# Where the values of a head pair are pooled on TensorE, and where VectorE copies them: a change of place inside a fixed order of work

## The chip, the cores and the metric

The kernel runs on one core of a Trainium2 chip. The metric is the device time of one execution in microseconds (us), as the median of several executions. The engines have names here as in the profile: PE is TensorE (matrix multiplications, with PEld its loading of weights), ACT is ScalarE, DVE is VectorE, POOL is GpSimd, SP is SyncE, whose queue issues the DMAs. Each engine runs its own list of instructions in order; a wait on a semaphore holds up everything behind it on that engine.

## The reference: what is computed

Attention in two parts, summed, and then two gated feed-forward layers. With 4 batches, 8 heads, 576 tokens and 64 values a head:

```
q_d, k_d, v_d = mean over groups of 4 tokens         # 144 pooled tokens
out_up    = repeat(softmax(scale * q_d k_d^T) v_d, 4)
mask      = |i - j| < 4
out_local = softmax(where(mask, scale * q k^T, -1e9)) v
x = out_up + out_local                               # 2304 tokens x 512
x = (sigmoid(x Wg1) * (x Wv1)) Wo1                   # 512 -> 1536 -> 512
x = (g * sigmoid(g) * (x Wv2)) Wo2,  g = x Wg2
```

## The kernel before

**Stages.** The attention goes over 16 units; a unit is one batch and a pair of heads (64 + 64 = 128 partitions). Behind it come the feed-forward layers, ten tiles of 512 or 384 tokens, in which every product is made of three matmuls (a number is split into a high and a low part). The first tile's first steps are woven into the attention's last ones.

**A unit.** The local attention works on five query blocks of 116 tokens, each against a window of 122 keys; the first four blocks ("full") and the fifth with the pooled attention ("rest") are handled apart. For unit u:

- `scores_full` and `scores_rest` (PE): scores of the blocks and of the pooled tokens into PSUM, over a mask.
- `top_full`, `top_rest`, `negate` (DVE): row maxima, times the negative scale.
- `exps_full`, `exps_rest` (ACT): exponentials with row sums.
- `add_eps`, `invert`, `norm_local`, `norm_pooled` (DVE): the division by the sums.
- `turn_full`, `turn_rest` (PE) with `take_full`, `take_rest` (ACT): transposes and their copies to SBUF.
- `weigh_full`, `weigh_rest` (PE): products with V; `weigh_rest` holds the fifth block and the pooled part.
- `gather_v` (PE, line 747): sums of groups of four V rows, as six matmuls with a constant 0/1 matrix; `take_v` (DVE, line 533) copies them out of PSUM to `v_sum`, which `weigh_rest` of the same unit reads.
- `copy_pooled`, `combine` (DVE, lines 538 and 549): the pooled result is repeated and added to the local one; SP stores it, and behind that store issues the loads of V and of Q and K four units on.
- `pool_qk` (POOL, lines 301, 303, 305): three additions that pool Q and K, started by the landing of their load.

**The order.** It is written out by hand, engine by engine, with the units overlapped. In one turn of PE's loop (`unit(h, i)`, unit u) stand: `scores_full(u+1)`, `gather_v(u-1)`, `weigh_full(u-1)`, `turn_rest(u-1)`, `scores_rest(u+1)`, `turn_full(u)`, `weigh_rest(u-1)`. The first turn has no `gather_v` or `weigh`; the last two units are finished inside the first feed-forward tile (`if start:`, lines 850 to 864), around `first_high` and `first_low`. ACT's turn is `take_full(u-1)`, `exps_rest(u)`, `take_rest(u-1)`, `exps_full(u+1)`. DVE's turn is `unit` (lines 555 to 577). A Python name `before` in these functions says whether there is a unit u-1.

**Waits.** `scores_full(u+1)` overwrites the PSUM bank that `exps_full(u)` reads, and waits for it. `gather_v` and `weigh_full` write banks that `combine` of the unit before reads, and wait for it (`combined`). `exps_full` waits for `negate`. After the attention, ACT splits the first weights (`split_hi`, line 385) and the first x, POOL makes the low parts (`split_lo`, and line 326), and `first_low` (lines 811, 812) waits for these.

Of the kernel before, what the change touches and what calls it, by code (L numbers as in the profile page):

```python
# [25 lines left out]
UNITS = BATCH * DC  # L26
# [7 lines left out]
AHEAD = 4  # L34
# [35 lines left out]
def local_group(head, blk):  # L70
    return FULL * head + blk if blk < FULL else LA + head
# [6 lines left out]
def build(nc, qk_t, v_win, constants, weights, out):  # L78
    with ExitStack() as ctx:
# [3 lines left out]
        def sem(name):  # L83
            return ctx.enter_context(nc.semaphore(name))
# [56 lines left out]
        v_pooled = sem("v_pooled")  # L141
# [11 lines left out]
        combined = sem("combined")  # L153
# [28 lines left out]
        def gathered(n):  # L182
            return ps[0:QT, OUT_BANK[1], 256 + P * n:256 + P * (n + 1)]
# [295 lines left out]
        def _(dve):  # L479
# [49 lines left out]
            def take_v(u, par):  # L529
                dve.wait_ge(v_gathered, u + 1)  # L530
                if not isinstance(u, int) or u > 1:
                    dve.wait_ge(weighed, 2 * (u - 1))
                nc.vector.tensor_copy(v_sum[:, par].rearrange("p n d -> p (n d)"),
                                      ps[0:QT, OUT_BANK[1], 256:256 + 2 * P]).then_inc(v_pooled, 1)
# [6 lines left out]
            def combine(u, h, par):  # L541

                dve.wait_ge(pooled_copied, u + 1)
                if not isinstance(h, int) or h > 0:

                    dve.wait_ge(x_stored[par], 16 * h)
                for bank, a, b in ((OUT_BANK[0], 0, SPLIT), (OUT_BANK[1], SPLIT, SEQ)):
                    n = (b - a) // POOLED
                    done = nc.vector.tensor_tensor(
                        x_out[:, par, a:b].rearrange("p (s r) -> p s r", r=POOLED),  # L550
                        ps[:, bank, 0:b - a].rearrange("p (s r) -> p s r", r=POOLED),
                        pooled_out[:, a // POOLED:b // POOLED].unsqueeze(2).to_broadcast([P, n, POOLED]), ALU.add)
                done.then_inc(combined, 1)

            def unit(u, h, par, before=True, after=True):


                n, pn = u + 1, 1 - par
                add_eps(u, False, par)
                invert(u, False, par)  # L560
                norm_local(u, 0, FULL, par)
                norm_local(u, FULL, LA, par)
                if before:
                    take_v(u - 1, pn)
                if after:
                    top_full(n, pn)
                    negate(n, False, pn)
                add_eps(u, True, par)
                invert(u, True, par)
                norm_local(u, LA, LG, par)  # L570
                norm_pooled(u, par)
                if after:
                    top_rest(n, pn)
                    negate(n, True, pn)
                if before:
                    copy_pooled(u - 1)
                    combine(u - 1, h - 1 + par, pn)

            def x_split_lo(g, c):
                dve.wait_ge(x_hi_done, DC * g + c + 1)  # L580
# [19 lines left out]
            with dve.Fori(1, UNITS // 2 - 1) as h:  # L600
# [6 lines left out]
            slot = w_slot[1].rearrange("p s m c n -> p s (m c n)")  # L607
            nc.vector.tensor_tensor(slot[:, 1, :], w_raw[:, 1, :], slot[:, 0, :].bitcast(F32),
                                    ALU.subtract).then_inc(w_lo_done, 1)
            take_v(UNITS - 1, 1)  # L610
            copy_pooled(UNITS - 1)
            combine(UNITS - 1, UNITS // 2 - 1, 1)

# [44 lines left out]
        def _(pe):  # L658
# [38 lines left out]
            def turn_full(u, par):  # L697

                for head in range(2):
                    pe.wait_ge(normed, 4 * u + head + 1)  # L700

                    if not isinstance(u, int) or u > 0:
                        pe.wait_ge(pt_ready, 4 * u + head - 1)
                    for blk in range(FULL):
                        last = nc.tensor.transpose(ps[0:KB, TURN_BANK[head], QB * blk:QB * (blk + 1)],
                                                   p_loc[:, par, local_group(head, blk), :], ident[0:QB, 0:QB])
                    last.then_inc(turned, 1)
# [32 lines left out]
            def gather_v(h, i):  # L740
                u, slot, rounds = AHEAD * h + i, i % AHEAD, h + i // AHEAD
                pe.wait_ge(v_in[slot], 16 * (rounds + 1))
                if not isinstance(u, int) or u > 0:
                    pe.wait_ge(combined, u)
                for n in range(2):
                    for w, blk in enumerate(POOL_BLOCKS[n]):
                        last = nc.tensor.matmul(gathered(n), gather[:, n, w, :], vw_in[0:KB, slot, blk, :],  # L747
                                                start=(w == 0), stop=(w == 2))
                last.then_inc(v_gathered, 1)

            def weigh_rest(h, i):
                u, slot, par = AHEAD * h + i, i % AHEAD, i % 2
                pe.wait_ge(pt_ready, 4 * (u + 1))
                pe.wait_ge(v_pooled, u + 1)
                for a in range(2):
                    nc.tensor.matmul(ps[HD * a:HD * (a + 1), OUT_BANK[1], 0:QB - LAST_SKIP],
                                     vw_in[0:KB, slot, FULL, HD * a:HD * (a + 1)],
                                     pt_loc[:, local_group(a, FULL), LAST_SKIP:QB], start=True, stop=True)
                for n in range(2):
                    for a in range(2):  # L760
                        last = nc.tensor.matmul(ps[HD * a:HD * (a + 1), OUT_BANK[1], SEQ - SPLIT:SEQ - SPLIT + SD],
                                                v_sum[:, par, n, HD * a:HD * (a + 1)], pt_pool[:, 2 * a:2 * a + 2, n, :],
                                                start=(n == 0), stop=(n == 1))
                last.then_inc(weighed, 1)

            def unit(h, i, before=True):

                u, par = AHEAD * h + i, i % 2
                scores_full(h, i + 1)
                if before:  # L770
                    gather_v(h, i - 1)
                    weigh_full(h, i - 1)
                    turn_rest(u - 1, 1 - par)
                scores_rest(h, i + 1)
                turn_full(u, par)
                if before:
                    weigh_rest(h, i - 1)

# [14 lines left out]
            def tile(g, n, w_first=None, start=False, end=False):  # L793
# [56 lines left out]
                if start:  # L850

                    u, h = UNITS - 1, ROUNDS - 1
                    gather_v(h, AHEAD - 2)
                    weigh_full(h, AHEAD - 2)
                    turn_rest(u - 1, 0)
                    turn_full(u, 1)
                    weigh_rest(h, AHEAD - 2)
                    pe.wait_ge(expd, 2 * UNITS)
                    first_high()
                    gather_v(h, AHEAD - 1)  # L860
                    weigh_full(h, AHEAD - 1)
                    turn_rest(u, 1)
                    first_low()
                    weigh_rest(h, AHEAD - 1)
# [76 lines left out]
```

## Time and profile before

| | |
|---|---|
| Time, median of 3 runs | 1054.57 us (1053.72 to 1054.65) |
| Profiled execution, its time | 1054.82 us |
| Its span (first to last instruction) | 1053.0 us |
| Busy: PE / PEld / DVE / ACT / POOL | 1030.1 / 898.0 / 347.1 / 311.2 / 128.9 us |
| Mean granted clock of PE | 0.987 |
| Attention, with the first steps of tile 0 | the first 165 us or so |

A row of the timeline reads: start, duration, engine, line of the kernel and operation, output and inputs, shapes, number of instructions, and in brackets the idle time of the engine ahead of it with the instruction that ended it. The trace counts each of these matmuls of 32-bit numbers twice, so the six of `gather_v` are twelve there. The ends of matmuls are modelled: the next row on PE may begin some hundredths of a us before such an end. In a row of the waits stand: who waited (engine, output, line), for whom, the total in us, how many times, the longest.

### The profile page before, as it was taken

How to read it: one execution, taken by the hardware profiler on the slowest of the kernel's cores; microseconds unless marked ns; L12 is line 12 of the kernel's file. 1: busy time of each engine (PE TensorE's matmuls, PEld its weight loads, DVE VectorE, ACT ScalarE, POOL GpSimd, SP SyncE). 2: the span in 40 equal slices, each digit the busy share in tenths (PEclk: the TensorE clock that was granted, in tenths of full speed). 3: DMA queues.
4: the chain of work that ended last, by engine and by line, in shares of the span. 5: the costliest groups of instructions: out<-in, count | busy, mean ns of one | idle time of the engine just before them, and what ended most of it. 6: DMA issues, size and time to landing. Idle time of an engine off the chain costs nothing.

```text
span 1053.0 us, 14289 instructions
## 1 busy us (share of the span) xinstructions
PE 1030.1 (98%) x5766; PEld 898.0 (85%) x5766; DVE 347.1 (33%) x636; ACT 311.2 (30%) x856; POOL 128.9 (12%) x79
## 2 busy tenths in 40 slices
PE   7999979999999999999999999999999999999998
PEld 5777768888888888899999988888888888999998
DVE  4888852112111311131221332232224222323222
ACT  4778873232111211121233421121112111212111
POOL 4233244330000000000015520000000000000000
PEclk6999999999999999999999999999999999999999
DMA  4344533211100200020043330010002000200000
GB/s 186 118 159 139 174 137 142 95 56 43 37 1 1 70 0 0 0 70 1 1 159 120 120 100 1 1 51 30 1 1 70 0 0 0 70 1 1 32 1 31
DMA packets 21163, 58.35 MB, mean 55 GB/s; under 512 B 1536, under 2 KB 5632, under 8 KB 21120
## 3 DMA queue, kind: packets, MB, share of 16 engines
q1 hardware_dynamic: 21120, 57.75, 16.1%
q8 instruction: 30, 0.49, 0.2%
q14 instruction: 13, 0.11, 0.0%
HBM read 43.59 MB, written 14.16 MB: 55 GB/s over the span
## 4 chain that ended last, share of the span: by engine, by line
PE 92%; ACT 5%; POOL 1%; DVE 1%; issue 1%; DMA 0%; ACTq 0%; SPq 0%; DVEq 0%
PE ps L822 19%; PE ps L823 19%; PE ps L824 19%; PE ps L841 9%; PE ps L842 9%; PE ps L843 9%; ACT p_loc L342 4%; PE ps L747 2%; PE ps L671 2%; PE ps L735 1%; PE ps L665 1%; ACT pt_pool L379 1%; POOL x_lo L326 1%; PE ps L714 0%; DMA consts<-in_constants 0%
## 5 line engine op out<-in xcount | busy, mean ns | idle before, releaser
L822 PE MATMUL ps<-x_hi,w_slot 128*128 128x512 f32 (+1 forms) x952 | 350.1, 368 | 1.8 <-DVE x_lo L582 1.8
L824 PE MATMUL ps<-x_hi,w_slot 128*128 128x512 f32 (+1 forms) x952 | 350.0, 368 | 0.0
L823 PE MATMUL ps<-x_lo,w_slot 128*128 128x512 f32 (+1 forms) x952 | 349.8, 367 | 0.0
L627 DVE TENSOR_TENSOR prod<-ps,sig 128x512 f32<-128x512 f32 (+1 forms) x120 | 76.6, 638 | 380.3 <-PE ps L824 365.7
L822 PEld LDWEIGHTS ps<-x_hi,w_slot 128*128 128x128 f32 x952 | 179.1, 188 | 24.8 <-DVE x_lo L582 2.2
L824 PEld LDWEIGHTS ps<-x_hi,w_slot 128*128 128x128 f32 x952 | 179.0, 188 | 22.4
L823 PEld LDWEIGHTS ps<-x_lo,w_slot 128*128 128x128 f32 x952 | 179.1, 188 | 22.0
L841 PE MATMUL ps<-h_hi,w_slot 128*128 128x512 f32 (+1 forms) x480 | 176.4, 368 | 0.0
L843 PE MATMUL ps<-h_hi,w_slot 128*128 128x512 f32 (+1 forms) x480 | 176.2, 367 | 0.0
L842 PE MATMUL ps<-h_lo,w_slot 128*128 128x512 f32 (+1 forms) x480 | 176.2, 367 | 0.0
L430 ACT ACTIVATE sig<-ps 128x512 f32<-128x512 f32 (+1 forms) x120 | 66.7, 555 | 360.9 <-PE ps L824 357.8
L440 ACT ACTIVATE h_hi<-prod 128x512 fp32r<-128x512 f32 (+1 forms) x120 | 70.7, 589 | 295.4 <-DVE prod L627 294.6
L311 POOL TENSOR_TENSOR w_slot<-w_raw,w_slot 128x1536 fp32r<-128x1536 f32 x23 | 80.4, 3494 | 411.8 <-ACT w_slot L385 411.8
L631 DVE TENSOR_TENSOR h_lo<-prod,h_hi 128x512 fp32r<-128x512 f32 (+1 forms) x120 | 76.9, 641 | 73.7 <-ACT h_hi L440 73.2
L621 DVE TENSOR_TENSOR sig<-ps,sig 128x512 f32<-128x512 f32 (+1 forms) x60 | 38.3, 638 | 190.1 <-ACT sig L430 190.1
L841 PEld LDWEIGHTS ps<-h_hi,w_slot 128*128 128x128 f32 x480 | 90.1, 188 | 11.7 <-DVE h_lo L631 0.2
L843 PEld LDWEIGHTS ps<-h_hi,w_slot 128*128 128x128 f32 x480 | 90.1, 188 | 11.3
L842 PEld LDWEIGHTS ps<-h_lo,w_slot 128*128 128x128 f32 x480 | 90.1, 188 | 11.1
L342 ACT ACTIVATE p_loc<-ps,bias 116x122 f32<-116x122 f32 x128 | 44.0, 374 | 5.8 <-DVE bias L503 5.8
L385 ACT ACTIVATE w_slot<-w_raw 128x1536 fp32r<-128x1536 f32 x24 | 35.4, 1476 | 4.0 <-DMA w_raw<-in_weights 4.0
L342 ACT ACTIVATION_READ_ACCUMULATOR p_loc<-ps,bias 116x1 f32 x128 | 28.2, 220 | 0.0
L521 DVE TENSOR_TENSOR p_loc<-p_loc,inv 116x488 f32<-116x488 f32 (+1 forms) x48 | 27.4, 598 | 1.1
(76 smaller groups left out, 603.7 us busy)
## 6 DMA issues: line engine op xcount, KB each, us to landing
w_raw<-in_weights SPq DMA_DIRECT2D x24, 768.0 KB, 4.3
qk_in<-in_qk_t SPq DMA_DIRECT2D x16, 576.0 KB, 4.3
x_raw<-activations SPq DMA_DIRECT2D x6, 1024.0 KB, 7.0
vw_in<-in_v_win SPq DMA_DIRECT2D x16, 320.0 KB, 3.2
activations<-x_out SPq DMA_DIRECT2D x16, 288.0 KB, 2.1
activations<-y_out SPq DMA_DIRECT2D x3, 1024.0 KB, 5.1
x_raw<-activations SPq DMA_DIRECT2D x4, 768.0 KB, 6.7
out<-y_out SPq DMA_DIRECT2D x3, 1024.0 KB, 5.1
```

The source lines that it names most:

```text
L311: nc.gpsimd.tensor_tensor(slot[:, 1, :], w_raw[:, B % 2, :], slot[:, 0, :].bitcast(F32), ALU.subtract).then_inc(w_lo_done, 1)
L342: last = nc.scalar.activation(p_loc[:, par, n, :], s[:, blk, :], ACT.Exp, bias=bias[:, par, n:n + 1], scale=SCALE, accum_out=total[:, par, ...
L430: nc.scalar.activation(sig[:, 0:n], ps[:, GV_BANKS[f % 2][0], 0:n], ACT.Sigmoid).then_inc(sig_done, 1)
L440: nc.scalar.activation(h_hi[:, f % 2, 0:n], prod[:, f % 2, 0:n], ACT.Copy).then_inc(h_hi_done, 1)
L627: nc.vector.tensor_tensor(prod[:, f % 2, 0:n], value, sig[:, 0:n], ALU.mult).then_inc(prod_done, 1)
L631: nc.vector.tensor_tensor(h_lo[:, f % 2, 0:n], prod[:, f % 2, 0:n], h_hi[:, f % 2, 0:n].bitcast(F32), ALU.subtract).then_inc(h_lo_done, 1)
L822: nc.tensor.matmul(ps[:, bank, 0:n], w[:, 0, :], x_hi[:, c, 0:n], start=(c == 0), stop=False)
L823: nc.tensor.matmul(ps[:, bank, 0:n], w[:, 0, :], x_lo[:, c, 0:n], start=False, stop=False)
L824: last = nc.tensor.matmul(ps[:, bank, 0:n], w[:, 1, :], x_hi[:, c, 0:n], start=False, stop=(c == DC - 1))
L841: nc.tensor.matmul(dst, w[:, 0, :], h_hi[:, f % 2, 0:n], start=(f == 0), stop=False)
L842: nc.tensor.matmul(dst, w[:, 0, :], h_lo[:, f % 2, 0:n], start=False, stop=False)
L843: last = nc.tensor.matmul(dst, w[:, 1, :], h_hi[:, f % 2, 0:n], start=False, stop=(f == FB - 1))
```

## The change

`gather_v` and `take_v` go to other places; nothing is computed otherwise.

- On PE, `gather_v(u)` stands at the end of unit u's own turn, behind `turn_full(u)` and ahead of `weigh_rest(u-1)`. Before, it stood one turn later, behind `scores_full`. The first turn now has one; in the first tile, the last unit's comes ahead of `first_high` rather than behind it.
- On DVE, `take_v(u)` stands at the end of unit u's turn, behind `combine(u-1)`. Before, it stood one turn later, between `norm_local` and `top_full`.
- `gather_v` writes the place that `take_v` reads, so it now waits for `take_v` of the unit before (`v_pooled`); for the combination it waits one unit less far (`combined`, u - 1).

```
@@ DVE, unit
                 norm_local(u, FULL, LA, par)
-                if before:
-                    take_v(u - 1, pn)
                 if after:
                     top_full(n, pn)
...
                 if before:
                     copy_pooled(u - 1)
                     combine(u - 1, h - 1 + par, pn)
+                take_v(u, par)
...
-            take_v(UNITS - 1, 1)
             copy_pooled(UNITS - 1)
@@ PE, gather_v
                 if not isinstance(u, int) or u > 0:
-                    pe.wait_ge(combined, u)
+                    pe.wait_ge(v_pooled, u)
+                if not isinstance(u, int) or u > 1:
+                    pe.wait_ge(combined, u - 1)
@@ PE, unit
                 if before:
-                    gather_v(h, i - 1)
                     weigh_full(h, i - 1)
                     turn_rest(u - 1, 1 - par)
                 scores_rest(h, i + 1)
                 turn_full(u, par)
+                gather_v(h, i)
                 if before:
                     weigh_rest(h, i - 1)
@@ PE, first tile
-                    gather_v(h, AHEAD - 2)
                     weigh_full(h, AHEAD - 2)
                     turn_rest(u - 1, 0)
                     turn_full(u, 1)
+                    gather_v(h, AHEAD - 1)
                     weigh_rest(h, AHEAD - 2)
                     pe.wait_ge(expd, 2 * UNITS)
                     first_high()
-                    gather_v(h, AHEAD - 1)
                     weigh_full(h, AHEAD - 1)
```

How the instructions stand on the engines follows from that. PE, one whole turn (the first behind the loop), before; `ps` is PSUM, and by their lines the rows are `scores_full` (665, 671), `gather_v` (747), `weigh_full` (735), `turn_rest` (714, 721), `scores_rest` (683, 686, 692), `turn_full` (705) and `weigh_rest` (756, 761):

```order
L665 MATMUL ps<-mask_r,ident_r 116x488 x2
L671 MATMUL ps<-qk_in 116x122 x8
L747 MATMUL ps<-vw_in,consts 72x128 x6
L735 MATMUL ps<-pt_loc,vw_in 64x116 x8
L714 MATMUL ps<-consts,p_loc 122x116 x2
L721 MATMUL ps<-consts,p_pool 72x72 x8
L683 MATMUL ps<-mask_r,ident_r 116x122 x2
L686 MATMUL ps<-qk_in 116x122 x2
L692 MATMUL ps<-qk_sum 72x144 x4
L705 MATMUL ps<-consts,p_loc 122x116 x8
L756 MATMUL ps<-pt_loc,vw_in 64x112 x2
L761 MATMUL ps<-pt_pool,v_sum 64x144 x4
```

The same turn of PE with the change (lines ahead of `gather_v` have numbers lower by 2):

```order
L663 MATMUL ps<-mask_r,ident_r 116x488 x2
L669 MATMUL ps<-qk_in 116x122 x8
L733 MATMUL ps<-pt_loc,vw_in 64x116 x8
L712 MATMUL ps<-consts,p_loc 122x116 x2
L719 MATMUL ps<-consts,p_pool 72x72 x8
L681 MATMUL ps<-mask_r,ident_r 116x122 x2
L684 MATMUL ps<-qk_in 116x122 x2
L690 MATMUL ps<-qk_sum 72x144 x4
L703 MATMUL ps<-consts,p_loc 122x116 x8
L747 MATMUL ps<-vw_in,consts 72x128 x6
L756 MATMUL ps<-pt_loc,vw_in 64x112 x2
L761 MATMUL ps<-pt_pool,v_sum 64x144 x4
```

The six gathering matmuls went from the third place of the turn to the place ahead of `weigh_rest`; `weigh_full` now follows `scores_full`.

DVE, the end of one turn and the beginning of the next in the loop, before; 538 and 549 are `copy_pooled` and `combine`, 510 to 521 `add_eps`, `invert` and `norm_local`, 533 `take_v`, 484 `top_full`, and behind "waits" stand the semaphores that a row waits for:

```order
L538 COPY pooled_out<-ps 128x144 [waits weighed]
L549 TENSOR_TENSOR x_out<-ps,pooled_out 128x464 [waits pooled_copied]
L549 TENSOR_TENSOR x_out<-ps,pooled_out 128x112
L600 UNCONDITIONAL_BRANCH
L600 ISA
L510 SCALAR_TENSOR_TENSOR total_eps<-total,repeats 116x8 [waits expd]
L516 RECIPROCAL inv<-total_eps 116x8 [waits eps_added]
L521 TENSOR_TENSOR p_loc<-p_loc,inv 116x488 [waits inverted] x2
L532 ISA [waits v_gathered]
L533 COPY v_sum<-ps 72x256 [waits weighed]
L482 ISA
L484 TENSOR_REDUCE top<-ps 116x8 [waits scored]
```

The same stretch of DVE with the change:

```order
L538 COPY pooled_out<-ps 128x144 [waits weighed]
L549 TENSOR_TENSOR x_out<-ps,pooled_out 128x464 [waits pooled_copied]
L549 TENSOR_TENSOR x_out<-ps,pooled_out 128x112
L533 COPY v_sum<-ps 72x256 [waits weighed,v_gathered]
L599 UNCONDITIONAL_BRANCH
L599 ISA
L510 SCALAR_TENSOR_TENSOR total_eps<-total,repeats 116x8 [waits expd]
L516 RECIPROCAL inv<-total_eps 116x8 [waits eps_added]
L521 TENSOR_TENSOR p_loc<-p_loc,inv 116x488 [waits inverted] x2
L482 ISA
L484 TENSOR_REDUCE top<-ps 116x8 [waits scored]
```

The copy of the gathered values went from ahead of `top_full` to behind `combine`, and it is the next unit's: it copies what PE gathered in the same turn.

## Rows read from the trace of the kernel before

**Rows 1.** The page, chain of work that ended last: shares of the span.

```profile
PE 92%; ACT 5%; POOL 1%; DVE 1%; issue 1%; DMA 0%; ACTq 0%; SPq 0%; DVEq 0%
```

**Rows 2.** Waits from 156 us to the end: TensorE's own for data.

```profile
PE ps L822 <- DVE x_lo L582: 1.8, 1, 1.8
```

**Rows 3.** Waits from 0 to 165 us.

```profile
ACT pt_loc L374 <- PE ps L721: 29.0, 16, 4.1
...
PE ps L665 <- ACT p_loc L342: 9.6, 15, 2.4
```

**Rows 4.** Timeline of TensorE, one turn: start us, us, engine, line, operation.

```profile
65.06 0.70 PE L665 MATMUL ps<-mask_r,ident_r 116*116 116x488 f32 x2 [0.53 <-ACT p_loc L342]
...
66.71 1.53 PE L747 MATMUL ps<-vw_in,consts 122*72 122x128 f32 x12
68.17 1.01 PE L735 MATMUL ps<-pt_loc,vw_in 122*64 122x116 f32 x16
...
71.05 1.01 PE L705 MATMUL ps<-consts,p_loc 116*122 116x116 f32 x8
...
73.43 0.70 PE L665 MATMUL ps<-mask_r,ident_r 116*116 116x488 f32 x2 [0.53 <-ACT p_loc L342]
```

**Rows 5.** Timeline of VectorE, ScalarE and GpSimd beside that turn.

```profile
65.02 0.82 DVE L549 TENSOR_TENSOR x_out<-ps,pooled_out 128x464 f32<-128x464 f32 x2
...
66.19 1.63 DVE L521 TENSOR_TENSOR p_loc<-p_loc,inv 116x488 f32<-116x488 f32 x2
...
68.37 0.42 DVE L533 COPY v_sum<-ps 72x256 f32<-72x256 f32 x1 [0.55 <-PE ps L747]
68.71 1.16 DVE L484 TENSOR_REDUCE top<-ps 116x8 f32<-116x976 f32 x1
...
69.70 0.36 ACT L374 ACTIVATE pt_loc<-ps 122x232 f32<-122x232 f32 x1 [1.69 <-PE ps L721]
...
69.91 0.17 DVE L503 TENSOR_TENSOR bias<-top,neg_scale 116x8 f32<-116x8 f32 x1
...
70.54 0.36 ACT L342 ACTIVATE p_loc<-ps,bias 116x122 f32<-116x122 f32 x1
...
73.17 0.95 POOL L305 TENSOR_TENSOR qk_sum<-qk_sum,qk_in 128x288 f32<-128x288 f32 x1
...
74.53 1.24 DVE L521 TENSOR_TENSOR p_loc<-p_loc,inv 116x488 f32<-116x488 f32 x2
```

**Rows 6.** Timeline of VectorE: one `add_eps` at 124, then a turn without GpSimd's sums.

```profile
124.26 0.83 DVE L510 SCALAR_TENSOR_TENSOR total_eps<-total,repeats 116x8 f32<-116x8 f32 x1
...
131.98 0.82 DVE L549 TENSOR_TENSOR x_out<-ps,pooled_out 128x464 f32<-128x464 f32 x2
...
135.33 0.42 DVE L533 COPY v_sum<-ps 72x256 f32<-72x256 f32 x1 [0.94 <-PE ps L747]
...
139.91 0.31 DVE L538 COPY pooled_out<-ps 128x144 f32<-128x144 f32 x1 [0.28 <-PE ps L761]
...
140.25 0.82 DVE L549 TENSOR_TENSOR x_out<-ps,pooled_out 128x464 f32<-128x464 f32 x2
```

**Rows 7.** Timeline of TensorE and ScalarE at the end of the attention.

```profile
132.02 0.70 PE L665 MATMUL ps<-mask_r,ident_r 116*116 116x488 f32 x2 [0.53 <-ACT p_loc L342]
...
141.22 1.50 PE L747 MATMUL ps<-vw_in,consts 122*72 122x128 f32 x12 [1.36 <-DVE x_out L549]
...
145.02 1.49 ACT L385 ACTIVATE w_slot<-w_raw 128x1536 fp32r<-128x1536 f32 x1
...
156.53 0.79 PE L811 MATMUL ps<-x_lo,w_slot 128*128 128x512 f32 x1 [3.35 <-POOL x_lo L326]
```

**Rows 8.** Timeline of TensorE near the start: the first gather.

```profile
23.81 2.59 PE L747 MATMUL ps<-vw_in,consts 122*72 122x128 f32 x12
```

**Rows 9.** Busy time by stretch: PE, PEld, DVE, ACT, POOL, granted clock, DMA.

```profile
156.50:162.20 5.70, 5.67 (x13) 4.46 (x14) 0.00 (x0) 1.34 (x2) 3.40 (x1) 0.50 0.21 84
```

More of the change, by code:

```diff
@@ L562, in unit @@
                 norm_local(u, FULL, LA, par)
-                if before:
-                    take_v(u - 1, pn)
                 if after:
@@ L577, in unit @@
                     combine(u - 1, h - 1 + par, pn)
+                take_v(u, par)
             def x_split_lo(g, c):
@@ L609, in _ @@
                                     ALU.subtract).then_inc(w_lo_done, 1)
-            take_v(UNITS - 1, 1)
             copy_pooled(UNITS - 1)
@@ L743, in gather_v @@
                 if not isinstance(u, int) or u > 0:
-                    pe.wait_ge(combined, u)
+                    pe.wait_ge(v_pooled, u)
+                if not isinstance(u, int) or u > 1:
+                    pe.wait_ge(combined, u - 1)
                 for n in range(2):
@@ L770, in unit @@
                 if before:
-                    gather_v(h, i - 1)
                     weigh_full(h, i - 1)
@@ L775, in unit @@
                 turn_full(u, par)
+                gather_v(h, i)
                 if before:
@@ L852, in tile @@
                     u, h = UNITS - 1, ROUNDS - 1
-                    gather_v(h, AHEAD - 2)
                     weigh_full(h, AHEAD - 2)
@@ L856, in tile @@
                     turn_full(u, 1)
+                    gather_v(h, AHEAD - 1)
                     weigh_rest(h, AHEAD - 2)
@@ L859, in tile @@
                     first_high()
-                    gather_v(h, AHEAD - 1)
                     weigh_full(h, AHEAD - 1)
```

## The prediction, made before the changed kernel ran

> **What bounds the kernel now.** I read the chain of work that ended last first: TensorE holds 92% of it, ScalarE 5% [rows 1]. Then the waits behind 156 us: there TensorE waited for data once, 1.8 us [rows 2]. The two feed-forward layers are therefore TensorE's own work; the change doesn't touch them, and they keep their length. What it can move lies in the attention stage and in its last steps, up to about 160 us. The waits of that stage [rows 3]: TensorE waited 9.6 us in 15 pieces at `scores_full` for ScalarE's exponentials, the longest (2.4 us) ahead of the first pair's, where nothing else is there to do; 7.2 us are left in 14 pieces. ScalarE waited 29.0 us in 16 pieces for `turn_rest`.
>
> One turn of TensorE [rows 4] goes from 65.06 to 73.43 us, 8.37 us, of which it waited 0.53: its work is 7.84 us. Where the 0.53 come from [rows 4, 5]: `scores_full` at 65.06, the gather of V at 66.71, `weigh_full` at 68.17, `turn_rest` behind it; ScalarE stood idle for 1.69 us until it could copy what `turn_rest` wrote (69.70), began the next exponentials at 70.54, and TensorE began the next `scores_full` at 73.43, 2.89 us on. So the gather (68.17 - 66.71 = 1.46 us) stands inside a loop in which ScalarE waits for TensorE and TensorE then waits for ScalarE.
>
> **The change, part by part.** *TensorE.* The six gathering matmuls move from behind `scores_full` to behind `turn_full`; none is added, so the work of a turn stays 7.84 us. Counting from `scores_full`, `weigh_full` comes at 1.65 instead of 3.11 us, and ScalarE can begin its copies at 4.64 - 1.46 = 3.18 us; it is free at 69.70 - 1.69 - 65.06 = 2.95. Its copies take 0.84 (69.70 to 70.54), so from ScalarE's side the exponentials could begin at 4.02 instead of 5.48.
>
> *VectorE is next.* The exponentials need the negated maxima of `top_full`. In the new order `weigh_rest` comes behind the gather, so the chain that leads to them starts at the end of `weigh_rest`, one turn earlier: 0.05 to the pooled copy (`weigh_rest` ends at 132.02 + 7.84 = 139.86, the copy starts at 139.91), 0.34 to the combination [rows 6, 7], 1.17 from there to `norm_local` (65.02 to 66.19), 0.34 for `take_v`, now in between (68.37 to 68.71), 1.24 for `norm_local`, or 1.63 where GpSimd was busy, 1.20 for `top_full` (68.71 to 69.91), 0.22 for the negation and the hand-over (0.17 and 0.05), 2.89 for the exponentials: 7.45 us, or 7.84 with the longer `norm_local` [rows 5]. That lies beside one whole turn of TensorE, which takes 7.84. As long as the chain is no longer than a turn, TensorE doesn't wait for it; where it is longer, by a chain of C us, the turn becomes (7.84 + C) / 2, since the loop spans two turns.
>
> *VectorE's own load.* A turn without GpSimd's sums took 140.25 - 131.98 = 8.27 us with 0.94 and 0.28 idle [rows 6]: 7.05 us of work. That leaves 0.79 us in a turn of 7.84 for the time that GpSimd's sums hold VectorE up. In the turn at 65 us it was 8.37 - 0.55 - 7.05 = 0.77. The sums start from a load that SyncE issues behind the store of a combination, so they keep their distance from it: the last ends at 74.12, 8.28 us after the combination's end (65.84), which is 0.44 us into a turn of 7.84. There stands now `take_v`, which reads PSUM and took 0.34. So I expect the same 0.8 us of hold-up, at the edge of what fits, and nothing on the path.
>
> *Waits that are added or come forward.* `weigh_full` is the first now to wait for the combination of the pair before; all of TensorE's turn is queued behind it. The combination ends 0.05 + 0.34 + 0.82 = 1.21 us after `weigh_rest`, TensorE saw such an end 0.15 later (141.07 to 141.22 [rows 6, 7]), and `weigh_full` comes up at 1.65: 0.29 to spare. The gather's new wait, for `take_v` of the pair before, is met about 4 us ahead; its price lies between nothing (`weigh_full` with three waits began 0.07 before the modelled end of the work ahead of it) and the 0.05 of a hand-over, 0.6 us in 12 turns. Below nothing: at the end of a turn TensorE may save that 0.07 too, 0.9 us in 13. I take zero for both. `take_v` waits for nothing new behind the combination, except in the first turn, where it waits for the first gather with the next normalisation queued behind it; that is needed only after a whole `scores_full`, `weigh_full` and `turn_rest`, so it is free. The load of V is issued behind the combination four pairs earlier; the gather runs some 4 us sooner than it did, two turns after that load. No DMA, and nothing on SyncE or GpSimd, is moved.
>
> *The two ends.* In the first turn a gather is added, 2.59 us at the lower clock [rows 8], and at the end one leaves the path: TensorE's wait at 141.22 for the combination stays, but the gather of the last pair but one (1.50, less the overlap of 0.07) no longer stands between it and ScalarE's first weight split at 145.02, which starts GpSimd's splits and with them TensorE's restart at 156.53 [rows 7]. So as many gathers stand ahead of that split as before, and what goes is the waiting. The last pair's gather ran within the 3.35 us for which TensorE waited anyway before 156.53; now it delays the high parts of the first tile by about 1 us, inside the same wait.
>
> **The sum.** All 14 waits go: 7.2 us. For turns in which the chain and TensorE's work tie at 7.84 I give back 0.2. The profiled execution took 1054.82 us (span 1053.0), 0.25 above the median of 1054.57: 1054.82 - 7.0 = 1047.8, or 1047.6 as a median.
>
> **The rivals.** *GpSimd holds VectorE up for longer.* The order of VectorE changes under sums that come at a fixed time; if `add_eps` rather than `take_v` meets the last sum, it waits for it: such an operation took 0.83 us once [rows 6]. The chain becomes 7.45 + 0.83 = 8.28, the turn 8.06, and 12 turns give back 12 x 0.22 = 2.6: 1050. For it: `norm_local` was held up in the turn at 65 us; against it: in the turn at 74.53 it wasn't [rows 5].
>
> *Slower: VectorE becomes the bound.* If in every turn two operations with two SBUF inputs (`add_eps` and the second negation) are each held for 0.83, VectorE needs 7.05 + 1.66 = 8.71 us a turn; against 8.37 that is 12 x 0.34 = 4.1 more, less the 0.8 of the 7.2 that lies outside these 12 turns: 1057.9. It decides from about 1.6 us of hold-up a turn; 0.77 was seen. The Trainium skill's page "SBUF — State Buffer", section "Who interferes with whom", has the rule from which this would come: a VectorE instruction with two SBUF inputs and a GpSimd instruction that reads SBUF shut each other out for the whole instruction, whichever starts first. By that rule, 0.83 and 1.63 are such waits, as the rows show, and copies out of PSUM, `take_v` among them, are free of it.
>
> *No gain.* If the path came out at 8.9 us, or VectorE at about 8.37, by a hold-up between those two, the turn stays where it was: 1054.
>
> *The clock.* TensorE restarted at 156.53 after 3.35 us idle and ran 5.7 us at a granted clock of 0.50, 1.2 GHz [rows 7, 9]: half of it, 2.85 us, is lost. The idle stretch will be somewhat longer (about 4 us by the steps above), which changes nothing if the clock had fallen anyway, as it had. If the low level lasts twice as long, 1050.5; if it lasts half as long, 1046.2. At the start the level decides in the same way whether the added gather costs 2.59 or 1.53, and what follows it: about 1 us either way.
>
> **How the numbers follow.** My forecast 0.64 (1045.5 to 1049), longer hold-up 0.17 (1050), the clock 0.07 (1050.5), no gain 0.07 (1054), slower 0.05 (1057.9). The low end of the range is the forecast with the 0.9 of hand-overs and 1.4 of clock in its favour and a little more, 1044.8; the high end takes in the longer hold-up with 1 us of clock against it, 1051.2; the last two cases stay outside. A measurement of this kernel can tell about 0.2%, 2.1 us, from no change: faster 0.88, same 0.07, slower 0.05.
>
> **What would show it.** Right: turns of 7.8 to 7.9 us between `scores_full` and the next, hardly any wait of TensorE for the exponentials, ScalarE's wait for `turn_rest` down to some tenths of a us and a new short one for the negated maxima; ScalarE's first weight split about 7 us earlier than 145.02, and TensorE's restart as much earlier than 156.53. Wrong: turns over 8.0 with `add_eps` or the second negation lasting 0.5 us and more (VectorE), a wait of `weigh_full` for the combination, or a restart that comes 7 us earlier with a longer stage at 0.50 behind it.

## The result: about 10 us faster, some 3 us more than forecast

The changed kernel took 1044.48 us (median of 4 executions, 1039.91 to 1045.01) beside 1054.35 for the kernel before (4, 1053.72 to 1054.65): a ratio of 0.990, 95% interval 0.987 to 0.993. A second set gave 0.990 (0.988 to 0.993). The forecast was 1047.6, with 1044.8 as the low end.

| us | before | after | difference | forecast |
|---|---|---|---|---|
| Profiled execution (its span) | 1054.82 (1053.0) | 1045.01 (1043.2) | -9.81 | -7.0 |
| Start to the fourth `scores_full` | 31.58 | 30.28 | -1.30 | +0.6 |
| The 12 turns from there to the sixteenth `scores_full` | 100.44 | 93.51 | -6.93 | -6.2 |
| From there to `first_low` | 24.51 | 22.95 | -1.56 | -1.43 |
| `first_low` to the end | 896.47 | 896.46 | 0 | 0 |

The last column takes the forecast's sum apart. Its 7.2 us of waits are 12 x 0.53 = 6.36 in the 12 turns, of which it gave back 0.2, and 0.84 ahead of them; one gather (1.46 at the full clock) is added ahead of them, and one (1.43) goes behind them. That the last row agrees to 0.01 us is partly luck: in the traces of the experiments below that leave the end of the attention unfilled, `first_low` to the end took 893.5 to 896.3 us, according to TensorE's granted clock.

The page of after, chain of work that ended last, answers [rows 1]:

```profile
PE 92%; DVE 3%; ACT 2%; issue 1%; POOL 1%; DMA 0%; DVEq 0%; SPq 0%; ACTq 0%
```

ScalarE's share fell from 5% to 2%, and VectorE's rose from 1% to 3%: VectorE's chain stands now where ScalarE's wait stood. The waits of after from 0 to 155 us (us in total, times, longest) answer [rows 3]:

```profile
ACT p_loc L342 <- DVE bias L503: 14.2, 14, 3.4
...
ACT pt_loc L374 <- PE ps L719: 8.2, 16, 2.2
...
PE ps L663 <- ACT p_loc L342: 4.8, 5, 3.3
PE ps L811 <- POOL x_lo L326: 4.7, 1, 4.7
```

ScalarE's wait for `turn_rest` fell from 29.0 to 8.2 us, and a new one, for the negated maxima, took its place. TensorE's wait for the exponentials fell from 9.6 us in 15 pieces to 4.8 in 5; without the one ahead of the first pair's (2.36 before, 3.35 now) from 7.2 in 14 to 1.5 in 4.

One turn of TensorE after, its timeline, answers [rows 4]:

```profile
61.60 0.70 PE L663 MATMUL ps<-mask_r,ident_r 116*116 116x488 f32 x2
...
63.26 1.01 PE L733 MATMUL ps<-pt_loc,vw_in 122*64 122x116 f32 x16
...
66.14 1.01 PE L703 MATMUL ps<-consts,p_loc 116*122 116x116 f32 x8
66.98 1.48 PE L747 MATMUL ps<-vw_in,consts 122*72 122x128 f32 x12
68.39 0.41 PE L756 MATMUL ps<-pt_loc,vw_in 122*64 122x112 f32 x4
...
69.22 0.70 PE L663 MATMUL ps<-mask_r,ident_r 116*116 116x488 f32 x2
```

`weigh_full` follows `scores_full`, nothing waits, and the turn takes 69.22 - 61.60 = 7.62 us. Beside it, VectorE's and ScalarE's timelines answer [rows 5]:

```profile
63.21 0.15 DVE L510 SCALAR_TENSOR_TENSOR total_eps<-total,repeats 116x8 f32<-116x8 f32 x1
...
63.64 1.25 DVE L521 TENSOR_TENSOR p_loc<-p_loc,inv 116x488 f32<-116x488 f32 x2
...
64.78 0.36 ACT L374 ACTIVATE pt_loc<-ps 122x232 f32<-122x232 f32 x1 [0.26 <-PE ps L719]
...
66.20 0.36 ACT L342 ACTIVATE p_loc<-ps,bias 116x122 f32<-116x122 f32 x1 [0.47 <-DVE bias L503]
```

ScalarE waited 0.26 us for `turn_rest` instead of 1.69, and then 0.47 for VectorE's maxima. A turn in which VectorE was held is the one at 38 us; the timelines of VectorE, GpSimd and TensorE:

```profile
39.44 0.34 DVE L510 SCALAR_TENSOR_TENSOR total_eps<-total,repeats 116x8 f32<-116x8 f32 x1
...
40.05 1.84 DVE L521 TENSOR_TENSOR p_loc<-p_loc,inv 116x488 f32<-116x488 f32 x2
```

```profile
39.83 0.96 POOL L305 TENSOR_TENSOR qk_sum<-qk_sum,qk_in 128x288 f32<-128x288 f32 x1
```

```profile
46.12 0.70 PE L663 MATMUL ps<-mask_r,ident_r 116*116 116x488 f32 x2 [0.52 <-ACT p_loc L342]
```

`norm_local` took 1.84 us instead of 1.25 beside GpSimd's last sum; maxima and exponentials came later by that, and TensorE waited 0.52. The turn from 37.91 to 46.12 took 8.21. Of the 12 turns seven took 7.62 to 7.65, the others 7.84 to 8.21; the mean is 7.79.

The end of the attention after, TensorE, answers [rows 7]; below it the busy time by stretch (PE, PEld, DVE, ACT, POOL, granted clock of PE, DMA), which answers [rows 9]:

```profile
132.84 1.01 PE L733 MATMUL ps<-pt_loc,vw_in 122*64 122x116 f32 x16 [1.36 <-DVE x_out L549]
...
146.74 0.79 PE L811 MATMUL ps<-x_lo,w_slot 128*128 128x512 f32 x1 [4.71 <-POOL x_lo L326]
```

```profile
148.00:151.00 3.00, 3.00 (x8) 2.32 (x8) 0.00 (x0) 0.44 (x1) 2.12 (x1) 0.50 0.04 16
151.00:154.00 3.00, 3.00 (x19) 2.17 (x18) 0.00 (x0) 0.16 (x1) 0.00 (x0) 0.73 0.00 0
```

The wait of 1.36 for the combination is still there, but `weigh_full` rather than a gather stands behind it. `first_low` came 9.79 us earlier, after 4.71 us idle instead of 3.35, and behind it TensorE ran, as before, at half the clock, 1.2 GHz, for some 6 us.

The start, two rows of after and the row of before that tells them apart:

```profile
20.06 2.77 PE L747 MATMUL ps<-vw_in,consts 122*72 122x128 f32 x12
22.48 0.88 PE L663 MATMUL ps<-mask_r,ident_r 116*116 116x488 f32 x2
```

```profile
20.81 1.16 PE L665 MATMUL ps<-mask_r,ident_r 116*116 116x488 f32 x2 [0.41 <-ACT p_loc L342]
```

In both kernels the second `scores_full` began at 13.2 to 13.4 us. The third came at 22.48 with the added gather, at 20.81 without. But the turn behind it took 7.80 us after and 10.77 before. The granted clock shows why:

```profile
22.00:25.00 3.00, 3.00 (x36) 2.53 (x37) 2.07 (x6) 1.60 (x10) 0.00 (x0) 0.85 0.00 0
```

```profile
22.00:25.00 3.00, 3.00 (x22) 2.78 (x23) 1.00 (x2) 1.73 (x10) 0.00 (x0) 0.50 0.03 5
```

The first row is after, the second before: half the clock until about 23 us after, until about 26 before.

### The profile page after: what moved, and what is told of

It reads as the page before. It is cut to its first block, busy times and chain, and to the rows that moved or that the text cites. A ratio compares the mean times of both kernels' runs of the same rounds, so it can differ in the third digit from the quotient of the medians.

```text
span 1043.2 us, 14288 instructions
## 1 busy us (share of the span) xinstructions
PE 1024.4 (98%) x5766; PEld 896.8 (86%) x5766; DVE 344.1 (33%) x636; ACT 312.6 (30%) x856; POOL 128.8 (12%) x79
## 4 chain that ended last, share of the span: by engine, by line
PE 92%; DVE 3%; ACT 2%; issue 1%; POOL 1%; DMA 0%; DVEq 0%; SPq 0%; ACTq 0%
PE ps L822 19%; PE ps L823 19%; PE ps L824 19%; PE ps L841 9%; PE ps L842 9%; PE ps L843 9%; ACT p_loc L342 1%; PE ps L747 1%; PE ps L669 1%; PE ps L703 1%; PE ps L733 1%; DVE top L484 1%; PE ps L663 1%; POOL x_lo L326 1%; PE ps L690 0%
## 5 line engine op out<-in xcount | busy, mean ns | idle before, releaser
L822 PE MATMUL ps<-x_hi,w_slot 128*128 128x512 f32 (+1 forms) x952 | 350.0, 368 | 1.8 <-DVE x_lo L581 1.8
L822 PEld LDWEIGHTS ps<-x_hi,w_slot 128*128 128x128 f32 x952 | 179.2, 188 | 24.8 <-DVE x_lo L581 2.2
```

The source lines that it names most:

```text
L822: nc.tensor.matmul(ps[:, bank, 0:n], w[:, 0, :], x_hi[:, c, 0:n], start=(c == 0), stop=False)
```

## The experiments

A is the changed kernel, B the one before. B itself scattered from 1050.7 to 1056.3 over the 48 executions beside these runs, so medians tell about 2 us; the turns within one trace tell hundredths. "Turns" are the 12 from the fourth to the sixteenth `scores_full`.

**Which half of the change earns?** `gather_only` is A with the copy back in its old place.

```
@@ DVE, unit
                 norm_local(u, FULL, LA, par)
+                if before:
+                    take_v(u - 1, pn)
...
                     combine(u - 1, h - 1 + par, pn)
-                take_v(u, par)
```

> One part alone: the gather on TensorE moves as in the change, the copy take_v stays between norm_local and top_full of the next turn, where it has nothing to wait for any more. Theory (the gain is TensorE's: the gather leaves the loop between ScalarE and TensorE): the chain from weigh_rest to the exponentials is as long as with the change, since take_v lies on it in either place; turns of 7.63 with some longer ones, time within 2 us of the changed kernel's 1044.5. Rival (the copy's new place shields add_eps from GpSimd's last sum): add_eps or norm_local meets that sum in most turns, turns of about 8.0, time 1047 to 1049.

Measured: 1044.54 us (1044.23 to 1048.87), ratio 0.992 (0.989 to 0.995); turns 95.84 us against 93.51 in A's first trace and 94.12 in its second. So most of the gain is the gather's: 4.6 of the 6.93 us of the turns. The mean turn, 7.99, is the rival's, and the time doesn't show it: `first_low` came at 148.99, against 146.74 and 148.36 in A, but from there to the end this trace took 893.51 us instead of A's 896.46, with less time at the low clock. In its place behind `combine` the copy spares about 2 us of turns, 1.0 of them in the longest turn (9.23 against 8.21). Where they come from, VectorE from 31 to 125 us, grouped by line (count, busy us, mean ns), first `gather_only`, then A:

```profile
L521 DVE TENSOR_TENSOR p_loc<-p_loc,inv 116x488 f32<-116x488 f32 x24 | 17.4, 766 | 0.4
...
L503 DVE TENSOR_TENSOR bias<-top,neg_scale 116x6 f32<-116x6 f32 x11 | 5.7, 521 | 0.4
```

```profile
L521 DVE TENSOR_TENSOR p_loc<-p_loc,inv 116x488 f32<-116x488 f32 x24 | 15.5, 688 | 0.4
...
L510 DVE SCALAR_TENSOR_TENSOR total_eps<-total,repeats 116x8 f32<-116x8 f32 x12 | 5.6, 466 | 0.0
...
L503 DVE TENSOR_TENSOR bias<-top,neg_scale 116x6 f32<-116x6 f32 x12 | 3.6, 298 | 0.4
```

`norm_local` and the second negation are held longer by GpSimd's sums with the copy in the old place; `add_eps` is held in both alike (5.6 us).

**Is it GpSimd that makes turns longer than 7.63?** `pool_one` and `pool_five` are A with one and five sums on GpSimd instead of three; the two that `pool_five` adds take a term away and add it again.

```
@@ pool_one
-                nc.gpsimd.tensor_tensor(qk_sum[:, par], four[:, :, :, 0], four[:, :, :, 1], ALU.add).then_inc(qk_step, 1)
...
-                nc.gpsimd.tensor_tensor(qk_sum[:, par], qk_sum[:, par], four[:, :, :, 3], ALU.add).then_inc(qk_pooled, 1)
+                nc.gpsimd.tensor_tensor(qk_sum[:, par], four[:, :, :, 0], four[:, :, :, 1], ALU.add).then_inc(qk_pooled, 1)
@@ pool_five
+                for step, (op, r) in enumerate(((ALU.add, 1), (ALU.subtract, 1), (ALU.add, 2))):
+                    pool.wait_ge(qk_step, 4 * u + 1 + step)
+                    nc.gpsimd.tensor_tensor(qk_sum[:, par], qk_sum[:, par], four[:, :, :, r], op).then_inc(qk_step, 1)
```

> The change, with one of GpSimd's three sums a unit and two left out (the pooled queries and keys are then sums of two tokens rather than four). Theory (the turns longer than 7.63 us, five or six of twelve with the change, come from VectorE's operations with two SBUF inputs being held while a sum runs): with a third of the sums nearly all turns are 7.63, twelve turns take 91.6 to 92.2 instead of 93.5 us, time 1042.5 to 1043.3. Rival (the longer turns come from TensorE's wait for something else, a load or the combination): the same turns stay long, time 1044.5.

> The change, with five sums a unit on GpSimd instead of three (one addition is undone and made again; the result stays the same). This prices the rival by which VectorE becomes the bound. Theory: VectorE has about 7.05 us of work a turn and 0.6 to 0.8 to spare; two more sums of 0.95 us meet more of its operations, 0.5 to 1.0 us more of hold-up a turn, turns of 8.0 to 8.4, time 1047 to 1052. Rival (hold-ups are a matter of the first and last sum only): turns as with three sums, 1044.5 to 1045.5.

Measured: `pool_one` 1042.51 us (1040.61 to 1044.07), ratio 0.989 (0.986 to 0.991), every one of its 12 turns 7.62 or 7.63, together 91.52. The one sum still held the second negation in five of these turns (0.63 to 0.74 us instead of 0.17), and there that cost nothing. Two of its `scores_full`:

```profile
60.73 0.70 PE L659 MATMUL ps<-mask_r,ident_r 116*116 116x488 f32 x2
68.35 0.70 PE L659 MATMUL ps<-mask_r,ident_r 116*116 116x488 f32 x2
```

`pool_five` took 1056.15 us (1052.75 to 1060.11), ratio 1.0015 (0.9998 to 1.0032): the whole gain was gone. Its turns took 8.28 to 9.02, together 103.58, more than B's 100.44 and more than was expected. One of them, VectorE and TensorE:

```profile
66.44 0.70 PE L664 MATMUL ps<-mask_r,ident_r 116*116 116x488 f32 x2 [1.11 <-ACT p_loc L343]
...
75.18 0.70 PE L664 MATMUL ps<-mask_r,ident_r 116*116 116x488 f32 x2 [1.05 <-ACT p_loc L343]
```

```profile
68.17 0.67 DVE L511 SCALAR_TENSOR_TENSOR total_eps<-total,repeats 116x8 f32<-116x8 f32 x1
...
69.12 1.83 DVE L522 TENSOR_TENSOR p_loc<-p_loc,inv 116x488 f32<-116x488 f32 x2
...
74.66 0.67 DVE L504 TENSOR_TENSOR bias<-top,neg_scale 116x6 f32<-116x6 f32 x1
```

Three operations were held: `add_eps` 0.67 instead of 0.15, `norm_local` 1.83 instead of 1.25, the second negation 0.67 instead of 0.17, together 1.6 us, and TensorE waited 1.05 at the turn's end. The forecast's slower rival, VectorE as the bound, is real, and with three sums it stayed away.

**What is the start worth?** `first_late` is A with the first gather back behind the second turn's `scores_full`. `start_part` is B with only the first gather and its copy moved into the first turn. In both, the first round of turns is also written out ahead of the loop. `start_fill` is A with one more matmul that nobody reads ahead of the first `scores_full` and three ahead of the second, so that TensorE idles less there.

```
@@ first_late, PE
                 scores_full(h, i + 1)
+                if late:
+                    gather_v(0, 0)
...
-                gather_v(h, i)
                 if before:
+                    gather_v(h, i)
                     weigh_rest(h, i - 1)
@@ start_part, PE
                 turn_full(u, par)
+                if not before:
+                    gather_v(0, 0)
@@ start_fill, PE
-WARM_UP = 3
+WARM_UP = 4
...
             scores_rest(0, 0)
+            for _ in range(3):
+                nc.tensor.matmul(ps[:, OUT_BANK[1], 0:384], sig[:, 0:P], sig[:, 0:384], start=True, stop=True)
             unit(0, 0, before=False)
```

> The change, but the first gather stays in its old place, behind scores_full of the second turn, with its copy behind norm_local; TensorE then has nothing to do for about 0.4 us ahead of that scores_full, as in the kernel before. Theory (with the first gather in that gap TensorE's clock rises about 3 us earlier, at 23 us rather than 26): the clock rises at about 26 us again, the third scores_full comes 1.3 to 1.9 us later than with the change, time about 1046. Rival (the moment of the rise is chance, and has nothing to do with the gap): rise at 23 us, time within 0.5 us of 1044.5.

> The kernel before with the start's part of the change alone: the first gather and its copy move into the first turn, where TensorE and VectorE have room; all later gathers and copies stay where they were. Theory (the first gather lies in a wait or ahead of the clock's rise there, so that it costs nothing and its old place comes free): from the second scores_full to the fourth 17 us or less instead of 18.2, then turns of 8.37; time 1.2 to 2.5 us below the kernel before, which with its scatter of some us will hardly show in the medians. Rival (the added gather costs its time, as the prediction had it): 18.2 us or more.

> The change with the fill at the start alone. Theory: 3.4 us less than the change, 1041, with first_low at the low level as before. Rival (the start is bound by loads and the exponentials, not by TensorE's clock): 1044 to 1044.5.

Measured, from the second `scores_full` to the third and on to the fourth:

| us | second to third | third to fourth | median |
|---|---|---|---|
| B | 7.44 | 10.77 | 1054.35 |
| A | 9.25 | 7.80 | 1044.48 |
| A, second set | 9.11 | 7.62 | 1044.23 |
| `first_late` | 7.44 | 10.69 | 1045.46 (1043.08 to 1046.57) |
| `start_part` | 7.90 | 6.92 | 1051.07 (1048.62 to 1052.98) |
| `start_fill` | 6.11 | 7.63 | 1039.27 (1038.43 to 1044.7) |

`first_late` has B's start and A's turns (94.02). `start_part` has B's turns (8.37 to 8.39 each) and a shorter start (its turn behind the third `scores_full` has no gather, 1.46 of the 3.85 by which it is shorter than B's), and is faster than B, 0.9976 (0.9962 to 0.9990): the first gather's move alone is worth 1 to 4 us. By the forecast's counting, one gather ahead of the fourth `scores_full` in either place, it would have been worth nothing. `start_fill` gained more than the 3.4 us expected of it: in its trace the fourth `scores_full` came 3.29 us earlier than in A, and another 2.86 us went behind `first_low` (893.60 to the end), where nothing was filled, but the clock was low for less time. Of the traces with the low level in that stretch, the six in which A's first turn has the gather (A twice and four kernels of this series) came from the second to the fourth `scores_full` in 16.7 to 17.1 us, B and `first_late` in 18.1 to 18.2. At the full clock the gather costs nothing; here `start_fill`:

```profile
17.43 1.48 PE L747 MATMUL ps<-vw_in,consts 122*72 122x128 f32 x12
19.36 0.71 PE L663 MATMUL ps<-mask_r,ident_r 116*116 116x488 f32 x2 [0.45 <-ACT p_loc L342]
```

Here B with the same matmuls (`before_both`, below), without a gather in that turn:

```profile
19.91 0.70 PE L665 MATMUL ps<-mask_r,ident_r 116*116 116x488 f32 x2 [1.76 <-ACT p_loc L342]
```

6.11 and 6.09 us from one `scores_full` to the next: TensorE has to wait for the exponentials there anyway, 1.76 without the gather and 0.45 with it. (`both_fill`, with the same start, took 7.01: in its trace the clock was at 0.50 from 16 to 19 us.) At the low level that wait is only 0.41 long in B, and the gather makes 1.81 us of delay (9.25 - 7.44); it is got back in the next turn, which in A ran almost whole at the full clock, 2.97 us shorter (10.77 - 7.80).

**Is the rest the clock?** It differs at both ends from trace to trace, so both ends were filled in both kernels. `both_fill` is `start_fill` with 17 more unread matmuls ahead of `first_low`, `tail_fill` has these 17 alone. `before_both` is B with the same start and 12 ahead of `first_low`, where its wait is shorter. `useful_fill` is `both_fill` with 8 of the 17 replaced by high-part products that the first tile needs anyway (they are left out later).

```
@@ tail_fill, PE
                     turn_rest(u, 1)
+                    for _ in range(17):
+                        nc.tensor.matmul(ps[:, GV_BANKS[1][0], 0:n], w_slot[0][:, 0, 0, 0, :], x_hi[:, 0, 0:n],
+                                         start=True, stop=True)
                     first_low()
@@ useful_fill, PE, ahead of first_low, and range(9) for range(17)
+                    pe.wait_ge(w_hi_done, 2)
+                    for m, bank in enumerate(GV_BANKS[1]):
+                        for c in range(DC):
+                            nc.tensor.matmul(ps[:, bank, 0:n], w_slot[1][:, 0, m, c, :], x_hi[:, c, 0:n],
+                                             start=(c == 0), stop=False)
```

> The change, with matmuls that nobody reads put where TensorE waits at the two ends: one more ahead of the first scores, three between the first and the second scores_full, 17 ahead of first_low. Theory (at each end the granted clock falls to 0.50 after a stretch in which TensorE waits, and rises again only some us into the work that follows): the clock stays at 1.00 from the second scores_full on, the fourth scores_full comes about 3.4 us earlier than with the change (low level from 13 to 23 us there), first_low runs 2.9 us shorter: 1038 to 1039. Rival (the low level at the ends lies beside waits for other engines and costs little): 1043 to 1044.5.

> The kernel before, filled in the same way (12 matmuls ahead of first_low, where the wait is shorter). Theory: the clock stays at 1.00 as well, 1047 to 1048.5, and the distance to the filled changed kernel is about 9 us: 6.9 from twelve turns, 1.5 at the end, 0.9 at the start, where the first gather now lies in a wait. Rival (of the change's gain of 10 us, some 2 to 3 us are the clock's, since with the change it rose at 23 rather than 26 us at the start): the distance between the two filled kernels is 7 to 8 us.

> The change with the fill ahead of first_low alone. Theory: 2.9 us less than the change, 1041.5, with first_low's 16 matmuls at about 0.23 us rather than 0.43. Rival (behind first_low TensorE then waits for the sigmoid or for the next weights instead): 1043.5 to 1044.5, with a wait of TensorE behind first_low of the same length.

> A version beyond the change: filled at the start as before, and ahead of first_low, behind nine matmuls that nobody reads, the eight high-part matmuls of the first tile's second block, which then needs only its low parts. Theory: TensorE's clock stays up at the end, and 8 x 0.23 = 1.8 us of work leave the path: 1036 to 1036.5, against 1038 with the plain fill. Rival (behind the shorter second block TensorE waits for the product of the first block or for the next weights): 1038.

> The changed kernel once more, for an interval from more executions and a second profile. Theory: 1044 to 1045 in most executions, single ones some us off, where the granted clock of the two ends differs; twelve turns in 93 to 94 us, the longer ones at other places than in the first profile, since they hang on when a load of queries and keys lands. Rival (the first profile's turns were a lucky case): twelve turns in over 94.5 us, 1046 and more.

Measured: `both_fill` 1038.06 us (1037.12 to 1039.23), ratio 0.986 (0.984 to 0.988); `before_both` 1048.80 (1046.73 to 1050.35), ratio 0.9955 (0.994 to 0.997). The fills didn't keep the clock up in every execution. In the profiled one of `before_both` it fell behind the wait of 1.76 us, and the turn behind the third `scores_full` took 9.99 us; its gather:

```profile
22.05 2.67 PE L747 MATMUL ps<-vw_in,consts 122*72 122x128 f32 x12
```

Of `both_fill` one execution had a mean granted clock of 1.0 and took 1037.12, of `before_both` two, with 1046.73 and 1046.94: 9.6 to 9.8 us apart, where the rival expected 7 to 8. So the gain as a whole isn't the clock's, as far as three executions tell. A once more beside them (`after_again`) took 1044.23 (1040.06 to 1046.38).

`tail_fill` took 1042.39 us (1042.0 to 1043.09), 2.1 below A; in its trace `first_low` to the end took 893.71 us, 2.75 less than in A. Its restart and the stretch around it:

```profile
147.09 0.50 PE L811 MATMUL ps<-x_lo,w_slot 128*128 128x512 f32 x1 [0.85 <-POOL x_lo L326]
```

```profile
145.00:148.00 3.00, 2.15 (x10) 1.48 (x9) 0.00 (x0) 2.77 (x2) 3.00 (x3) 1.00 0.77 297
148.00:151.00 3.00, 3.00 (x16) 2.21 (x16) 0.00 (x0) 0.60 (x1) 2.49 (x1) 1.00 0.10 40
```

The clock stayed at 1.00 behind 0.85 us idle; A had 0.50 behind 4.71. `useful_fill` took 1037.93 (1035.75 to 1040.99), ratio 0.985 (0.983 to 0.988). It and `both_fill` beat both kernels by 6 us and more. Whether the 8 useful matmuls earn anything beyond the unread ones, the medians don't tell. The traces do: from `first_low` to the end `useful_fill` took 891.80 us and `tail_fill` 893.71, with the clock alike in both, so 1.9 us, about the 1.8 that was expected of them.

## Why the prediction was nearly right, and where it was short

**Right: the loop.** The gather stood inside the loop in which ScalarE and TensorE wait for each other; taken out, the 14 waits of 0.4 to 0.5 us became four, most turns fell from 8.37 to TensorE's own work, and VectorE's chain became the next limit, at the edge. `gather_only` shows that the gather's move does most of it.

**Right: the prices of nothing.** `weigh_full` didn't wait for the combination in any of the 12 turns, and `gather_v` never for `take_v`. The wait of `take_v` for the first gather (2.1 us, once) lay where it was put.

**Right: the end.** -1.56 us against -1.43. The wait of 1.36 stayed, the gather of the last pair but one left the path, the first weight split came at 135.20 instead of 145.02, and `first_low` 11.54 behind it (11.51 before). The other 0.13 is the shorter hand-overs below. The wait ahead of `first_low` grew to 4.71, about the 4 us that were worked out; the stage at 0.50 behind it kept its length in this pair, so this rival changed nothing here. That was luck in part: in `gather_only` and `start_part`, with about A's and B's idle time ahead of it (4.68 and 3.37 us), it lasted some 3 us instead of 6. What it costs at its full length, `tail_fill` beside A shows: 2.75 us, where the forecast had read 2.85.

**The step that failed: "as many gathers stand ahead of that split as before, and what goes is the waiting".** The gather that the first turn gained was counted as a full one against the one that left the path at the end. It isn't one: at the full clock it lies whole within a wait for the first exponentials (`start_fill` against `before_both`, 6.11 and 6.09), and at the low level, where it took 2.77 us and held `scores_full` up by 1.81, the next turn was shorter by 2.97. Of these, 0.74 is the shorter turn (8.37 - 7.63), and 2.23 the clock. Start to fourth `scores_full` gave -1.30 where the steps make +0.6: 1.9 of the 2.8 us by which the sum fell short. Without the 2.23 us of clock the measured time would have been about 1046.7 (an estimate, 1044.48 + 2.23), inside the range; but the two filled kernels, in the executions at the full clock, lie 9.6 to 9.8 us apart as well, so the sum of 7.0 is too small there too, where the gather lies in a wait. The forecast had read the first gather's row [rows 8], 2.59 us at the lower clock, and said that the level matters "about 1 us either way"; it didn't follow that turn and the next one down to the fourth `scores_full`. `start_part` confirms the sign, on the kernel before.

**Mis-sized: the work of a turn.** 7.84 was taken as unchanged by the order; it was 7.63. Saving the 0.07 of the hand-over at the turn's end had been named, and priced zero. The rest lies where the gather now stands, read against the row of `weigh_rest` before:

```profile
72.00 0.41 PE L756 MATMUL ps<-pt_loc,vw_in 122*64 122x112 f32 x4
```

From `turn_full` to the next step it was 0.95 us (71.05 to 72.00) with `weigh_rest` next, and 0.84 (66.14 to 66.98) with the gather next; from the gather to the next step 1.46 [rows 4], now 1.41. With the 0.07 that is 0.23, which covers the 0.21. In 12 turns it makes 2.5 us more gain.

**Mis-sized the other way: what GpSimd gives back.** 0.2 us in all was allowed. Over 7.63 a turn, A's 12 turns gave back 93.51 - 12 x 7.63 = 1.95, and `pool_one` gave back nothing (91.52). The hold-up itself was no longer than the forecast's 0.8 a turn: by the grouped lines about 6 us in 12 turns, 0.5 a turn, 3.8 of it on `add_eps` (5.6 - 12 x 0.15). What failed is that it would fall on `take_v` behind the combination. The sums start when their load lands, and their start moved against the turn: 0.13 us behind a `scores_full` in one turn (38.04 to 37.91), 0.91 ahead of it in another (53.05 to 53.96). So they held `add_eps` most, the second negation and `norm_local` less. The forecast's condition, a chain no longer than a turn, failed by this in five turns of twelve. The Trainium skill's page "SBUF — State Buffer", section "Who interferes with whom", has the rule that a VectorE instruction with two SBUF inputs contends with a GpSimd instruction that reads SBUF. The traces agree: in the turn at 38 us `add_eps` took 0.34 us instead of 0.15 and `norm_local` 1.84 instead of 1.25, while the combination, with one input in PSUM, took 0.82 us beside the sums too.

Together: 1.9 at the start, 2.52 - 1.75 = 0.77 in the turns, 0.13 at the end: the 2.8 us.

**The rivals.** Longer hold-up (1050) was right in kind, with `add_eps` held as it said: five turns of 7.84 to 8.21 instead of 12 of 8.06, on a shorter turn. The slower one is what `pool_five` shows, at 1.6 us of hold-up a turn, the point that the forecast gave: 8.63 a turn in the mean, against 8.71. It needed two more sums.

**Left open.** At which moment the clock rises near the start differs from execution to execution: it was about 23 us in A and about 26 in B, about 21 in `start_part` (by the durations of its matmuls), and in `first_late` it rose at 18, fell at 22 and rose again at 25. That the unbroken work with the gather brings it forward fits the six traces against two, but no run held everything else fixed, and how much of the -1.30 is this is not settled.

## What to carry to other kernels

Work that nobody waits for soon belongs out of a loop in which two engines wait for each other; the gain is the wait, and the next limit is read off the other engines' chains. When a step moves forward by a turn, follow the first turns of the program one by one: an added step there may lie in a wait, and changes what comes behind it. Where two engines hold each other up, ask not only how long but which operation is hit, since a transfer's landing sets it and it wanders.

## What the runs showed that I had not expected

**The order of small matmuls costs time.** The same matmuls in another order took 7.63 us a turn instead of 7.84 (8.37 less the wait of 0.53). Of the 0.21, 0.07 is the hand-over that went with that wait; the rest lies between the groups, and why is not shown.

**The granted clock in the rows and TensorE's speed can disagree at the start.** In `after_again` the first row below is TensorE's timeline, the second the stretch around it:

```profile
14.55 1.16 PE L663 MATMUL ps<-mask_r,ident_r 116*116 116x488 f32 x2 [2.23 <-ACT p_loc L342]
```

```profile
13.00:16.00 3.00, 1.45 (x5) 0.82 (x7) 2.51 (x5) 3.00 (x19) 2.00 (x3) 1.00 0.65 197
```

The rows say 1.00, and the pair of matmuls took 1.16 us, as at 0.50 in B (20.81), not 0.70 as at 1.00 later. The durations are the safer reading there.

**Filling two waits with work that nobody reads** made A faster by about 6 us (`both_fill`), nearly two thirds of what the change itself brought.

**Behind one short wait the clock fell in some executions and not in others.** At the start of the second feed-forward layer TensorE waits once more for data (L822: 1.77 us, near 595 us in A). In eight of the thirteen traces, A's first and B's among them, the granted clock then fell to 0.50 for some 3 us, although TensorE was working again; in five it didn't, `gather_only`, with the same wait (1.78), among them. `tail_fill` with this stretch and `both_fill` without it took 893.71 and 892.12 us from `first_low` to the end: 1.6 us, which is part of the scatter of both kernels. What decides it, no run tests.
